# Gated scan with a leaky and an ELU MLP: two leaky slopes of each first-stage step move from VectorE to ScalarE

### What does this kernel compute?

```python
sig = 1.0 / (1.0 + np.exp(-f_logit))            # x, f_logit: (1, 6080, 256)
f = lower_bound + (1.0 - lower_bound) * sig
for t in range(S):
    h = f[:, t] * h + (1.0 - f[:, t]) * x[:, t]
    y[:, t] = h
# first MLP, d_ff 2048
h = y @ w_in
g = np.maximum(0.01 * h, h)
x = g @ w_out
# second MLP, d_ff 2048
h = x @ w_in2
g = np.where(h > 0.0, h, np.exp(np.minimum(h, 0.0)) - 1.0)
out = g @ w_out2
```

### What does the change do?

For the 40 steps of the first MLP, max(0.01 h, h) of block 11 and of the wide pair (blocks 12 and 22 in one operation) is no longer computed by VectorE as a scalar_tensor_tensor but by ScalarE as a Prelu activation, from `c` to `e`, both in SBUF. The Prelu of block 11 stands ahead of the snapshots `snap5` and `snap2` in ScalarE's queue; that of the wide pair stands after `extra` and before `split_w`. These are the places where the second MLP has its exponentials. Nothing changes in the second MLP.

```diff
             def from_hidden11(s):
                 sc.wait_ge(c11_ready, s + 1)
-                sc.wait_ge(g11_ready, s)
-                nc.scalar.activation(e[:, 0, cols(s)], c[:, 0, cols(s)], ACT.Exp).then_inc(exp11, 1)
+                if s == 0:
+                    sc.wait_ge(g0_ready, UNITS)
+                else:
+                    sc.wait_ge(g11_ready, s)
+                if s < LEAKY_STEPS:
+                    nc.scalar.activation(e[:, 0, cols(s)], c[:, 0, cols(s)], ACT.Prelu, alpha=SLOPE).then_inc(leaky11, 1)
+                else:
+                    nc.scalar.activation(e[:, 0, cols(s)], c[:, 0, cols(s)], ACT.Exp).then_inc(exp11, 1)
...
             def from_hidden_w(s):
                 sc.wait_ge(c12_ready, s + 1)
                 sc.wait_ge(c22_ready, s + 1)
-                sc.wait_ge(g_w_ready, s)
-                nc.scalar.activation(e[:, 1:3, cols(s)], c[:, 1:3, cols(s)], ACT.Exp).then_inc(exp_w, 1)
+                if s == 0:
+                    sc.wait_ge(g0_ready, UNITS)
+                else:
+                    sc.wait_ge(g_w_ready, s)
+                if s < LEAKY_STEPS:
+                    nc.scalar.activation(e[:, 1:3, cols(s)], c[:, 1:3, cols(s)], ACT.Prelu, alpha=SLOPE).then_inc(leaky_w, 1)
+                else:
+                    nc.scalar.activation(e[:, 1:3, cols(s)], c[:, 1:3, cols(s)], ACT.Exp).then_inc(exp_w, 1)
...
# ScalarE, step(s)
-                if s >= LEAKY_STEPS:
-                    from_hidden11(s)
+                from_hidden11(s)
                 snap5(s)
                 snap2(s)
...
                 extra(s)
+                from_hidden_w(s)
                 if s < LEAKY_STEPS:
                     split_w(s)
-                else:
-                    from_hidden_w(s)
...
# VectorE
-            def leaky_11(s):
...
-                nc.vector.scalar_tensor_tensor(out=g, in0=h, scalar=SLOPE, in1=h, op0=ALU.mult, op1=ALU.max).then_inc(leaky11, 1)
-
-            def leaky_both(s):
...
-                nc.vector.scalar_tensor_tensor(out=g, in0=h, scalar=SLOPE, in1=h, op0=ALU.mult, op1=ALU.max).then_inc(leaky_w, 1)
...
# VectorE, step(s)
                 if s >= LEAKY_STEPS:
                     expm1_11(s)
                     act11(s)
-                else:
-                    leaky_11(s)
...
                 add12(s)
                 add22(s)
-                if s < LEAKY_STEPS:
-                    leaky_both(s)
-                else:
+                if s >= LEAKY_STEPS:
                     split11(s)
                 extra(s)
```

More of the change, by code:

```diff
@@ L820, in act_w @@
                                                op0=ALU.max, op1=ALU.add).then_inc(elu_w, 1)
-            def leaky_11(s):
[L823 to L827, removed]
-                else:
-                    ve.wait_ge(g11_ready, s)
-                nc.vector.scalar_tensor_tensor(out=g, in0=h, scalar=SLOPE, in1=h, op0=ALU.mult, op1=ALU.max).then_inc(leaky11, 1)
-            def leaky_both(s):
[L833 to L837, removed]
-                else:
-                    ve.wait_ge(g_w_ready, s)
-                nc.vector.scalar_tensor_tensor(out=g, in0=h, scalar=SLOPE, in1=h, op0=ALU.mult, op1=ALU.max).then_inc(leaky_w, 1)
             def act21(s):
```

### Where does the old version spend its time?

One profiled execution on the slowest core, in us unless ns is written; L12 is line 12 of the kernel. 1 busy time (PEld: TensorE's weight loads), 2 busy tenths in 40 slices (PEclk: granted clock), 3 DMA queues, 4 the chain that ended last, 5 costly groups with the idle time before them and its releaser, 6 DMA issues.

```text
span 1022.5 us, 12438 instructions
## 1 busy us (share of the span) xinstructions
PE 1013.8 (99%) x4374; PEld 817.9 (80%) x4374; DVE 819.4 (80%) x1066; ACT 613.1 (60%) x949; POOL 47.5 (5%) x69
## 2 busy tenths in 40 slices
PE   9999999999999999999999999999999999999998
PEld 6888788788788888888888888888888888888886
DVE  7674887788787788788889888888888888888775
ACT  6664545545544644556676767676666767666664
POOL 0231200000000000022200000000000000000000
PEclk9999999999999999999999999999999999999999
DMA  6412100200300300103130110020011011001001
GB/s 201 145 31 99 54 1 18 107 1 1 124 0 1 106 19 1 60 11 103 42 114 1 42 39 1 1 82 1 1 42 42 1 42 42 0 1 42 1 1 41
DMA packets 24830, 42.41 MB, mean 41 GB/s; under 512 B 2240, under 2 KB 13504, under 8 KB 24768
## 3 DMA queue, kind: packets, MB, share of 16 engines
q1 hardware_dynamic: 24192, 41.36, 11.8%
q10 hardware_dynamic: 576, 0.26, 0.1%
HBM read 29.16 MB, written 12.45 MB: 41 GB/s over the span
## 4 chain that ended last, share of the span: by engine, by line
PE 96%; DVE 2%; ACT 1%; issue 1%; ACTq 0%; DVEq 0%
PE y_ps L1059 17%; PE y_ps L1061 17%; PE y_ps L1060 17%; PE a_ps L1050 8%; PE a_ps L1052 8%; PE a_ps L1051 8%; PE c_ps L1050 4%; PE c_ps L1052 4%; PE c_ps L1051 4%; PE b_ps L1050 2%; PE b_ps L1052 2%; PE b_ps L1051 2%; PE a_ps L1081 1%; PE a_ps L1082 1%; PE a_ps L1083 1%
## 5 line engine op out<-in xcount | busy, mean ns | idle before, releaser
L1059 PE MATMUL y_ps<-g_hi,w_out_hi 128*128 128x512 f32 (+1 forms) x760 | 299.1, 394 | 1.1 <-DVE g_lo L854 0.9
L1060 PE MATMUL y_ps<-g_lo,w_out_hi 128*128 128x512 f32 (+1 forms) x760 | 298.3, 392 | 0.0
L1061 PE MATMUL y_ps<-g_hi,w_out_lo 128*128 128x512 f32 (+1 forms) x760 | 298.3, 392 | 0.0
L1059 PEld LDWEIGHTS y_ps<-g_hi,w_out_hi 128*128 128x128 f32 x760 | 142.7, 188 | 36.8 <-DVE g_lo L854 3.0
L1061 PEld LDWEIGHTS y_ps<-g_hi,w_out_lo 128*128 128x128 f32 x760 | 142.8, 188 | 32.7
L1060 PEld LDWEIGHTS y_ps<-g_lo,w_out_hi 128*128 128x128 f32 x760 | 142.8, 188 | 32.1
L522 ACT CAST g_hi<-e 128x1024 fp32r<-128x1024 f32 (+1 forms) x87 | 91.1, 1047 | 107.2 <-DVE e L840 106.0
L1050 PE MATMUL a_ps<-x_hi,w_in_hi 128*128 128x512 f32 (+1 forms) x352 | 138.7, 394 | 1.7 <-ACT c L462 1.2
L1051 PE MATMUL a_ps<-x_lo,w_in_hi 128*128 128x512 f32 (+1 forms) x352 | 138.5, 394 | 0.0
L1052 PE MATMUL a_ps<-x_hi,w_in_lo 128*128 128x512 f32 (+1 forms) x352 | 138.5, 394 | 0.0
L792 DVE TENSOR_TENSOR c<-c,b_ps 128x512 f32<-128x512 f32 (+1 forms) x88 | 60.3, 685 | 66.7 <-PE b_ps L1052 56.0
(11 more groups left out here) (108 smaller groups left out, 1474.5 us busy)
## 6 DMA issues: line engine op xcount, KB each, us to landing
f_in<-f_logitT SPq DMA_DIRECT2D x10, 512.0 KB, 5.0
x_in<-xT SPq DMA_DIRECT2D x10, 512.0 KB, 6.2
mid<-result SPq DMA_DIRECT2D x10, 512.0 KB, 3.5
x_in<-mid SPq DMA_DIRECT2D x5, 1024.0 KB, 5.0
outT<-result SPq DMA_DIRECT2D x9, 512.0 KB, 2.7
w_in_raw<-w_in SPq DMA_DIRECT2D x32, 128.0 KB, 2.6
result<-w_out SPq DMA_DIRECT2D x8, 256.0 KB, 4.6
w_out_raw<-w_out SPq DMA_DIRECT2D x8, 256.0 KB, 2.8
```

The lines of the kernel that those rows point to most:

```text
L1059: nc.tensor.matmul(out, w_out_hi[:, p, at], hi, start=(p == 0 and j == 0), stop=False)
L1060: nc.tensor.matmul(out, w_out_hi[:, p, at], lo, start=False, stop=False)
L1061: last = nc.tensor.matmul(out, w_out_lo[:, p, at], hi, start=False, stop=(p == H - 1 and j == 1))
```

### How fast was the old version?

| | |
|---|---|
| median of 3 runs | 1024.21 us (1023.88 to 1025.13) |
| the profiled execution | 1024.29 us, its span 1022.5 us |
| PE busy | 1013.8 us (99%), 4374 matmuls |
| DVE busy | 819.4 us (80%) |
| ACT busy | 613.1 us (60%) |
| granted TensorE clock | 1.00 |
| chain that ended last, by engine | PE 96%, DVE 2%, ACT 1%, issue 1% |

### What happened to the run time?

About level: a run takes 0.18% more time than it did.

| | before | after |
|---|---|---|
| median of 20 runs each | 1024.72 us (1023.12 to 1027.4) | 1026.93 us (1024.7 to 1028.56) |
| ratio after / before | | 1.0018, 95% interval 1.0010 to 1.0025 |
| profiled execution, its span | 1024.29, 1022.5 us | 1027.14, 1024.3 us |
| mean granted clock of the profiled execution | 1.000 | 0.998 |

The account below looks back on a forecast made before the run. The prediction took TensorE to bound the kernel in the changed stage. It added 0.93 us for step 0's longer ScalarE queue to 1024.21 us and subtracted nothing: 1025.2 us, range 1023.8 to 1027.0 us.

Parts of the forecast that it names:

- the start of the sum: Whole kernel: the time of the kernel before from which the forecast started, 1024.21 us.
- 39 of the 40 changed steps: First-MLP steps other than step 0: the new ScalarE work fits idle time, so they give nothing and cost nothing.
- the cost in step 0: Step 0's full ScalarE queue: the wide Prelu stands ahead of the snapshot TensorE waits for and adds 0.93 us.
- The term for the longer queue: ScalarE's queue in step 0: the wide Prelu adds what the cast of the same 128x1024 shape adds, 0.93 us.
- The two waits: TensorE's waits of 1.2 and 0.9 us were to grow to about 3.0 us together.
- 1024.21 + 0.93, and nothing off: Whole kernel: starting time plus the longer queue in step 0, with no gain subtracted, about 1025.2 us.
- The strongest way to the other side: Block 11's Prelu late in five steps: TensorE waits some 0.3 us more ten times, 1028 us; over 0.2% slower: 0.11.

### Why was the prediction right in place and short in size?

The forecast was 1025.2 us, with a range of 1023.8 to 1027.0 us. The measured 1026.93 us lies inside by 0.07 us, and the same kernel measured again took 1027.64 us: that the range held is luck, since the larger part of the miss has a cause that it didn't count. Of the miss of 1.8 us, 0.5 us is the start of the sum (1024.21 us from three runs, 1024.72 us from 20), and 1.3 us is the price of the change, 2.2 us and not 0.93 us.

It expected that 39 of the 40 changed steps would neither give nor cost anything, since TensorE works there without a wait and both new ScalarE instructions fall into idle time. That held. With step 0 alone put back on VectorE and 39 steps changed the kernel took 1024.35 us, beside 1024.93 us for the kernel before (ratio 0.9993, 0.9983 to 1.0002, so a small gain isn't excluded). VectorE's 73 us of saved work were worth nothing that could be resolved, and apart from the one in step 1 VectorE ended no wait of TensorE there.

It expected the cost in step 0, where result copies, a weight cast and two tanh fill ScalarE's queue ahead of a snapshot that TensorE waits for. That held too: with step 0 alone changed the kernel took 1027.65 us, as much as with all 40 steps. It is the wide pair's Prelu, not block 11's: with block 11 alone moved in all 40 steps the time was 1024.69 us, with the wide pair alone 1026.18 us.

The term for the longer queue was 0.93 us, taken from the cast of the same shape. It measured 1.09 us from the Prelu's start to that of the next instruction, which reads its result. Another 0.2 us came from the VectorE operation that ends the second wait (1.40 us and not 1.22 us). The two waits were to grow from 2.1 to 3.0 us; they grew to 3.4 us (2.3 and 1.1 us).

The step that failed is the sum, "1024.21 + 0.93, and nothing off": it treated a longer wait as costing its own length. **The main cause of the measured 2.2 us is that TensorE, idle in step 1 for 3.4 us and not for 2.1 us, then works at a granted clock of 0.50 (1.2 GHz) for a stretch.** From the end of the second wait to the first matmul of step 2 that writes b_ps the kernel before took 7.07 us; the changed kernel took 8.64 us in one profiled execution (107.75 to 116.39) and 9.87 us in another (108.18 to 118.05). That is 1.6 and 2.8 us for the same matmuls. Filling the first wait with 8 matmuls of zeros, with the snapshot as late as ever, brought this stretch to 7.10 us and the changed kernel to 1024.88 us, a ratio to the kernel before of 1.0001 (0.9992 to 1.0010).

The longer idleness itself adds 1.3 us (from the copy that heads ScalarE's queue to the end of the second wait, 99.86 to 107.13 before and 99.23 to 107.75 after). With the clock's 1.6 to 2.8 us that is more than 2.2 us. One reason is that the kernel before pays for the clock as well in part of its executions. Of its 86 executions beside the experiments, the 37 with a mean clock of 0.998 or less took 1025.7 us on average and the other 49 took 1024.4 us, so that this costs it some 0.5 us on average (an estimate from these means). Of the changed kernel all 32 executions had 0.998 or less.

The strongest way to the other side named late snapshots in ten steps. No such wait was in the trace: TensorE waited for nothing from 112 to 520 us.

What stays open is how exactly the 2.2 us divide. By the traces the changed kernel with its first wait filled should still be 1.3 us above the kernel before with its wait filled. The medians differ by 0.6 us, the ratios by 0.8 us, and the intervals of about 0.9 us each way cover both. With the two tanh moved out of step 0, where neither kernel's clock falls, the two differ by 1.2 us by the medians and 1.1 us by the traces, so there the longer idleness costs about its own length.

Why the clock falls in one execution and not in another of the same kernel stays open too.

The gain that lay there was not in the slopes. With the two tanh moved out of step 0 into step 1, where ScalarE has idle time, the kernel before fell to 1021.95 us, ratio 0.9970 (0.9959 to 0.9982), and the changed kernel to 1023.17 us.

### What carries over to other kernels?

When work moves to an engine that looks idle on average, look for the one step where its queue is full: the cost can arise there alone, as here, and a per-step condition or another place for optional work (here two tanh, one step later) removes it. Price a longer wait of TensorE by the granted clock in the stretches behind it as well, not by its length alone, since a busy share of 1.00 hides half the clock; filling the wait with harmless matmuls shows how much of its cost is the clock, and may remove that part.

### What had not been expected of the hardware

- The granted clock fell to 0.50 behind short waits with matmuls between them: in the changed kernel 2.32 and 1.08 us, 2.0 us apart from start to start of the work that follows them, and once behind waits of 1.2 and 0.9 us (with block 11 alone moved).
- The second wait wasn't needed for it. In three profiled executions (step 0 alone changed, the wide pair alone moved, half the Prelu in step 0) matmuls between the two waits already lasted 0.63 us and not 0.40 us, behind one wait of 2.3, 2.3 and 1.9 us.
- It fell in some executions and not in others of the same kernel. With a half-width Prelu in step 0, two executions at a mean clock of 1.00 took 1023.68 us on average and six at 0.996 took 1027.64 us.
- Half the Prelu's columns gave no less time (1027.2 us) than all of them (1026.93 us).
